# Delta-rule attention ahead of two expert layers: a new written order on every engine, and keys scaled after their transposition

## The chip, the cores and the metric

One Trainium2 chip, one of its cores. The metric is the device time of one execution of the whole program in microseconds (us), the median of several runs.

## What is computed

Three stages follow one another; the change touches only the first.

```
k_n = k / (norm(k) + 1e-6)                       # 4 batches x 8 heads, 768 positions, head size 48
for t in range(768):                             # each batch and head has a 48x48 state of its own
    y[t] = q[t] @ state
    v_old = k_n[t] @ state
    state += beta[t] * outer(k_n[t], v[t] - v_old)
x = y, heads side by side                        # 3072 tokens x 384
x = (s * relu(x @ w_in)**2 + b) @ w_out          # stage 2, hidden size 2048
out = gate * (relu(x @ w1[e]) @ w2[e])           # stage 3, the best of 8 experts for each token
```

## The kernel before

`delta_rule_attention` cuts the 768 positions into 6 chunks of 128 and the four batches into two halves. A **job** is one half in one chunk, (hf, c); there are 12. A job has two **groups**, i = 0 and 1, one batch of 8 heads each. Jobs of different halves share no state, so a job needs the state of the job two before it.

A job has two stages. **Prep** needs no state. GpSimd (POOL) squares the keys (L197), VectorE (DVE) and ScalarE (ACT) make the norm, POOL scales the keys by it (`kn`, L206) and those by beta (`kb`, L209). TensorE (PE) transposes `kn`, `kb` and `q` (L591), ACT copies them out (L280), PE multiplies keys with keys and queries (L604), DVE masks the one product (`l_full`, L435), ACT copies the other (`p_T`, L289), `l_full` is split in a high and a low part (ACT L294, POOL L225), and a triangular system is inverted: 7 small steps (PE L630, each copied out by ACT or DVE), a transposition of the off-diagonal blocks (L613), 4 large and 3 cross-block steps (PE L643 and L654, ACT L309, DVE L467 in turn). **Solve** reads the state (L663) and makes 6 rounds of: correction (PE L684), copy (ACT L315), gather (PE L697), residual (DVE L488). The last correction adds the sum of five deltas (L680); then come the old part of the output (L707), the change of the state (L716), the new part of the output (L726), the copy of the output (ACT L327) and its store.

The order is written out by hand, once for each engine, in a function `phase(prep, solve, ...)`. A phase interleaves the prep of one job with the solve of the job before it. Engines run their lists strictly in order and meet at semaphores. One phase stands ahead of a hardware loop, the loop `Fori(0, NC - 1)` holds two phases and turns 5 times, two phases stand behind it. In each list the two groups of a step stand next to each other:

```
            def delta_out(hf, c, it):
                for i in range(HG):
                    act.wait_ge(sh[hf]["d_mm"], HG * REFINE * c + HG * it + i + 1)
```

The PSUM banks `prep_bank` 0 to 3 serve the transposes, the products, the small and large steps (banks 0 and 1) and the off-diagonal transposes (2 and 3); `solve_bank` 0 to 3 serve the sums, outputs (0 and 1), deltas and state changes (2 and 3). SyncE (SP) issues all loads and stores from one queue: per job 2 loads of k, 4 of q, 2 of v and 4 stores.

## Time and profile before

| | us |
|---|---|
| median of 3 runs (lowest, highest) | 1202.07 (1200.33, 1203.25) |
| the profiled execution: its time | 1200.15 |
| its span, first to last instruction | 1198.4 |
| busy: PE, DVE, ACT, POOL | 1071.3, 602.5, 506.8, 368.6 |
| first DMA of stage 2 issued by SP, the end of attention | 490.1 |

The profiled execution's time is its span and 1.75 us around it. "Issue" as the cause of idle time means that the engine waited for nothing that the profile shows. A matmul's end is modelled, so that the gaps between matmuls are the sure part. An f32 matmul leaves two records, so that x16 are 8 instructions.

### The profile page before, as it was taken

The numbers are of one execution on the slowest core, as the hardware profiler recorded it, in microseconds if no ns is written. First come the engines' busy times: TensorE is split into PE (matmuls) and PEld (weight loads), VectorE is DVE, ScalarE is ACT, GpSimd is POOL, SyncE is SP. The second block draws the span as 40 slices with busy tenths as digits, with TensorE's granted clock in tenths as the row PEclk, the third lists the DMA queues.
The fourth block names the chain that finished last, engine by engine and source line by source line (L and its number), as shares of the span: only waits on it lengthen the run. The fifth ranks groups of instructions, "written<-read, shape, count | busy, mean of one in ns | idle before, by whom it ended". The sixth has DMA issues, their size and how long they took to land. (4 is left out here: it accounts for less than half of the span.)

```text
span 1198.4 us, 28627 instructions
## 1 busy us (share of the span) xinstructions
PE 1071.3 (89%) x11094; PEld 914.7 (76%) x11094; DVE 602.5 (50%) x1051; ACT 506.8 (42%) x1031; POOL 368.6 (31%) x309
## 2 busy tenths in 40 slices
PE   3897988897889889599999999999997499999997
PEld 3786877786778877478788787878785389888887
DVE  5656554565546655454434344343534654455555
ACT  3554554555545554344334243333332343333333
POOL 6534352444344430100505032040501622122222
PEclk9798888898989899799999999999997699999999
DMA  7021122112320200520101010000000704444333
GB/s 122 2 56 36 23 55 55 37 21 55 55 55 4 55 15 16 176 102 1 53 0 53 0 53 0 26 27 0 26 0 27 238 28 156 158 158 158 115 103 124
DMA packets 122322, 73.08 MB, mean 61 GB/s; under 512 B 77646, under 2 KB 112982, under 8 KB 122230
## 3 DMA queue, kind: packets, MB, share of 16 engines
q1 hardware_dynamic: 119830, 66.97, 20.5%
q10 hardware_dynamic: 2400, 4.72, 1.0%
q8 instruction: 78, 1.28, 0.5%
q14 instruction: 14, 0.11, 0.0%
HBM read 56.73 MB, written 14.94 MB: 60 GB/s over the span
## 5 line engine op out<-in xcount | busy, mean ns | idle before, releaser
L1045 DVE SCALAR_TENSOR_TENSOR m_act_r<-m_act_r,m_sb_col 128x512 f32<-128x512 f32 x96 | 84.0, 875 | 144.2 <-ACT m_act_r L972 144.2
L1363 POOL TENSOR_TENSOR e_w_lo<-e_w_raw,e_w_hi 128x384 fp32r<-128x384 f32 x64 | 72.7, 1145 | 176.7 <-ACT e_w_hi L1385 176.7
L1090 PE MATMUL m_hid<-m_x_hi,m_w_hi 128*128 128x512 f32 x288 | 113.6, 394 | 4.3 <-DVE m_x_lo L1033 4.3
L972 ACT ACTIVATE m_act_r<-m_hid 128x512 f32<-128x512 f32 x96 | 57.1, 595 | 142.0 <-PE m_hid L1090 140.2
L488 DVE TENSOR_TENSOR a_resid_b<-a_vb,a_solve 128x384 bf16<-128x384 f32 x144 | 75.7, 551 | 80.5 <-PE a_solve L663 64.0
L1048 DVE SCALAR_TENSOR_TENSOR m_g_lo<-m_act_r,m_sb_col,m_g_hi 128x512 fp32r<-128x512 f32 x96 | 75.5, 786 | 76.0 <-ACT m_g_hi L975 76.0
L1090 PE MATMUL m_out<-m_g_hi,m_w_hi 128*128 128x512 f32 x288 | 112.9, 392 | 0.8 <-DVE m_g_lo L1048 0.7
L1090 PE MATMUL m_hid<-m_x_lo,m_w_hi 128*128 128x512 f32 x288 | 113.1, 393 | 0.0
L1090 PE MATMUL m_hid<-m_x_hi,m_w_lo 128*128 128x512 f32 x288 | 113.1, 393 | 0.0
L975 ACT ACTIVATE m_g_hi<-m_act_r,m_sb_col 128x512 fp32r<-128x512 f32 x96 | 69.5, 724 | 102.6 <-DVE m_act_r L1045 102.6
L1090 PE MATMUL m_out<-m_g_lo,m_w_hi 128*128 128x512 f32 x288 | 112.2, 389 | 0.0
L1090 PE MATMUL m_out<-m_g_hi,m_w_lo 128*128 128x512 f32 x288 | 112.2, 389 | 0.0
L920 POOL TENSOR_TENSOR m_sq<-m_x_f 128x512 f32<-128x512 f32 x15 | 15.2, 1041 | 283.2 <-ACT m_x_f L982 283.2
L225 POOL TENSOR_TENSOR a_l_lo<-a_l_full,a_l_hi 128x1024 f16<-128x1024 f32 x24 | 56.0, 2335 | 107.6 <-ACT a_l_hi L294 107.6
L1432 DVE SCALAR_TENSOR_TENSOR e_h_lo<-e_bank,e_h_hi 128x512 fp32r<-128x512 f32 x56 | 38.4, 689 | 100.5 <-ACT e_h_hi L1398 100.5
L1398 ACT ACTIVATE e_h_hi<-e_bank 128x512 fp32r<-128x512 f32 x56 | 33.3, 597 | 129.1 <-PE e_bank L1462 129.1
L1462 PE MATMUL e_bank<-e_x_hi,e_w_hi 128*128 128x512 f32 x168 | 67.0, 399 | 16.2 <-POOL e_w_lo L1363 10.8
L697 PE MATMUL a_solve<-a_delta,a_l_hi 128*128 128x48 bf16 x960 | 61.9, 189 | 19.8 <-ACT a_delta L315 19.3
L1462 PE MATMUL e_bank<-e_w_hi,e_h_hi 128*128 128x384 f32 x224 | 76.0, 339 | 2.0 <-DVE e_h_lo L1432 2.0
L1462 PE MATMUL e_bank<-e_w_hi,e_h_lo 128*128 128x384 f32 x224 | 76.2, 340 | 0.0
L1462 PE MATMUL e_bank<-e_w_lo,e_h_hi 128*128 128x384 f32 x224 | 75.8, 338 | 0.0
L697 PEld LDWEIGHTS a_solve<-a_delta,a_l_hi 128*128 128x128 f16 x960 | 55.4, 99 | 25.3 <-ACT a_delta L315 25.1
(226 smaller groups left out, 2578.4 us busy)
## 6 DMA issues: line engine op xcount, KB each, us to landing
e_w_raw<-in_moe_w_dram SPq DMA_DIRECT2D x64, 384.0 KB, 7.0
e_x_raw<-x2T_scratch SPq DMA_DIRECT2D x8, 768.0 KB, 4.5
out_dram<-e_acc SPq DMA_DIRECT2D x7, 768.0 KB, 3.6
a_k_raw<-in_k_dram SPq DMA_DIRECT2D x24, 192.0 KB, 3.7
a_q_raw<-in_q_dram SPq DMA_DIRECT2D x48, 96.0 KB, 3.2
a_v_raw<-in_v_dram SPq DMA_DIRECT2D x24, 192.0 KB, 3.7
xT_scratch<-a_y_T SPq DMA_DIRECT2D x48, 96.0 KB, 2.0
m_x_raw<-xT_scratch SPq DMA_DIRECT2D x6, 768.0 KB, 4.4
```

Of the source, the lines that this page charges most:

```text
L225: nc.gpsimd.tensor_tensor(l_lo[:, gs(HG * hf + i), :], l_full[:, i, :, :], l_hi[:, gs(HG * hf + i), :], ALU.subtract).then_inc(sh[hf]["l_l ...
L488: nc.vector.tensor_tensor(split(resid_b, g), split(vb, g), sum_bank(i)[:, :, :, 0:D] .rearrange("c p r d -> c r p d"), ALU.subtract).then_ ...
L697: last = nc.tensor.matmul(sum_bank(i)[:, h % HP, half(h), 0:D], part[:, g * H + h, :], delta[:, it, g * H + h, :], start=False, stop=True, ...
L972: nc.scalar.activation(act_r[:, f % RING, :], hid[f % RING][:, :], ACT.Relu).then_inc(s["relu_ready"], 1)
L975: nc.scalar.activation(g_hi[:, f % RING, :], act_r[:, f % RING, :], ACT.Identity, bias=sb_col[:, 1:2]).then_inc(s["g_hi_ready"], 1)
L1045: nc.vector.scalar_tensor_tensor(out=r, in0=r, scalar=sb_col[:, 0:1], in1=r, op0=ALU.mult, op1=ALU.mult).then_inc(s["sq_ready"], 1)
L1048: nc.vector.scalar_tensor_tensor(out=g_lo[:, f % RING, :], in0=r, scalar=sb_col[:, 1:2], in1=f32(g_hi[:, f % RING, :]), op0=ALU.add, op1=A ...
L1090: i = nc.tensor.matmul(o, a, b, start=first and n == 0, stop=last and n == len(pairs) - 1)
L1363: nc.gpsimd.tensor_tensor(w1_lo[:, :, c], w1_raw[:, :, c], f32(w1_hi[:, :, c]), ALU.subtract).then_inc(s["w1_lo_ready"], 1)
L1398: nc.scalar.activation(h_hi[:, f % RING, :], hid[f % RING][:, :], ACT.Relu).then_inc(s["h_hi_ready"], 1)
L1432: nc.vector.scalar_tensor_tensor(out=h_lo[:, f % RING, :], in0=hid[f % RING][:, :], scalar=0.0, in1=f32(h_hi[:, f % RING, :]), op0=ALU.max ...
L1462: i = nc.tensor.matmul(o, a, b, start=first and n == 0, stop=last and n == len(pairs) - 1)
```

## The change

All twelve jobs compute what they did. What differs:

- **Three jobs in a phase.** `phase(prep, solve, following)` also holds the transposes and key products of the following job, and the first correction and gather of the prep job. A phase(None, None, (0, 0)) is added in front.
- **Groups a round apart.** Each step takes one group, and the lists of PE, ACT and DVE place group 1 of the solve about one round behind group 0. `sum_of_deltas` is a step of its own, ahead of the last residual's correction.
- **Keys.** `kb` and its transposes are gone. POOL scales keys into a buffer `kx` of its own for the transposition, and once more into `kn` for the state change. The transposed keys `kT` are multiplied on POOL by `b_rows`, beta spread over 64 partitions, into `kbqT`; `b_rows` comes by 4 new DMAs per job. The transposes use banks 2, 3, 0, 1 in this order.
- **Semaphores** count jobs, or jobs of one group, by `count(name, job, k, back)`. SP issues the loads of a job in the order q, k, v, beta, and one phase further ahead of the stores.

```diff
-        kb = sb("a_kb", [C, N, DP], F32)
+        kx = sb("a_kx", [C, HG * H, DP], F32)
...
+        b_rows = sb("a_b_rows", [C, N // 2, C], F32)
...
+        jobs_before = dict(norm_step=1, vb=2, kb=2, trans_mm=1, l_lo=1, off_out=1, large_out=1, rb=2, kv_mm=2, state=2, y_out=1)
...
+        def count(name, job, k, back=0):
+
+
+            per = by_job[name] if name in by_job else by_group[name]
+            hf, c = job
+            return 2 * per * c + per * (hf - back + jobs_before.get(name, 0)) + k
...
+        trans_bank = lambda n: prep_bank[(2, 3, 0, 1)[n]]
...
+            def load_b(hf, c):
+                for b in range(HG * hf, HG * hf + HG):
+                    for r in range(2):
+                        sp.dma_start(b_rows[DP * r:DP * r + DP, gp2(b), :],
+                                     beta[b, r * HP:(r + 1) * HP, bass.ds(c * C, C)].unsqueeze(0)
+                                     .to_broadcast([DP, HP, C])).then_inc(sh[hf]["b_in"], 16)
+
             def load_next(hf, c):
-                sp.wait_ge(sh[hf]["keys_ready"], 2 * HG * c + 2 * HG - 1)
+                sp.wait_ge(sj["trans_mm"], count("trans_mm", (hf, c), 4))
+                load_q(hf, c + 1)
+                for i in range(HG):
+                    sp.wait_ge(sg["kn"][i], count("kn", (hf, c), 1))
                 load_k(hf, c + 1)
-                sp.wait_ge(sh[hf]["trans_out"], 3 * HG * (c + 1))
-                load_q(hf, c + 1)
-                sp.wait_ge(sh[hf]["vb_ready"], c + 1)
+                for i in range(HG):
+                    sp.wait_ge(sg["kb"][i], count("kb", (hf, c), 1))
+                sp.wait_ge(sj["vb"], count("vb", (hf, c), 1))
                 load_v(hf, c + 1)
+                load_b(hf, c + 1)
...
+            load_next(0, 0)
+            with sp.Fori(0, NC - 2) as c:
+                load_next(1, c)
                 store_y(0, c)
-                load_next(1, c)
+                load_next(0, c + 1)
                 store_y(1, c)
+            load_next(1, NC - 2)
+            store_y(0, NC - 2)
+            store_y(1, NC - 2)
...
+            def square(job):
+                if job:
+                    hf, c = job
+                    gp.wait_ge(sh[hf]["k_in"], 16 * HG * (c + 1))
+                    gp.wait_ge(sj["norm_step"], count("norm_step", job, 1, 1))
+                    nc.gpsimd.tensor_tensor(ksq[:, :, :], k_raw[:, hs(hf), :], k_raw[:, hs(hf), :], ALU.mult
+                                            ).then_inc(sj["squared"], 1)
+
+            def keys_to_transpose(job, i):
+                if job:
+                    hf, c = job
+                    gp.wait_ge(sj["norm_step"], count("norm_step", job, 3))
+                    gp.wait_ge(sj["trans_mm"], count("trans_mm", job, 2 * i + 1, 1))
+                    nc.gpsimd.tensor_tensor(paired(kx, i), split(k_raw, HG * hf + i), per_head(rnorm, HG * hf + i), ALU.mult
+                                            ).then_inc(sg["kx"][i], 1)
+
+            def keys_to_keep(job, i):
+                if job:
+                    hf, c = job
+                    gp.wait_ge(sj["norm_step"], count("norm_step", job, 3))
+                    gp.wait_ge(sg["kv_mm"][i], count("kv_mm", job, 1, 2))
+                    nc.gpsimd.tensor_tensor(paired(kn, HG * hf + i), split(k_raw, HG * hf + i),
+                                            per_head(rnorm, HG * hf + i), ALU.mult).then_inc(sg["kn"][i], 1)
+
+            def scaled_keys(job, i):
+                if job:
+                    hf, c = job
+                    gp.wait_ge(sh[hf]["b_in"], 32 * HG * (c + 1))
+                    gp.wait_ge(sj["trans_out"], count("trans_out", job, 2 * i + 1))
+                    nc.gpsimd.tensor_tensor(kbqT[:, gp2(HG * hf + i), 0, :], kT[:, gp2(HG * hf + i), :],
+                                            b_rows[:, gp2(HG * hf + i), :], ALU.mult).then_inc(sg["kb"][i], 1)
...
+            def phase(prep, solve, following):
+                square(following)
+                masked_scores(solve, 0)
+                keys_to_transpose(prep, 1)
+                scaled_keys(prep, 0)
+                keys_to_keep(prep, 0)
+                keys_to_keep(prep, 1)
+                scaled_keys(prep, 1)
+                low_part(prep, 1)
+                scaled_values(prep)
+                low_part(prep, 0)
+                unit_diagonal(prep, 0)
+                keys_to_transpose(following, 0)
+                masked_scores(solve, 1)
+                unit_diagonal(prep, 1)
...
+            def phase(prep, solve, following):
+                scores(prep, 1, 0, 0)
+                scores(prep, 1, 1, 1)
+                delta_out(solve, 0, 1)
+                scores(prep, 1, 1, 0)
+                high_part(prep, 1)
+                small_out(prep, 0)
+                delta_out(solve, 1, 0)
+                small_out(prep, 1)
+                delta_out(solve, 0, 2)
+                small_out(prep, 2)
+                small_out(prep, 3)
+                root(following)
+                delta_out(solve, 1, 1)
...
+                large_out(prep, 1, 2)
+                update_out(solve, 1)
+                result_out(solve, 0)
+                transposed(following, 0)
+                large_out(prep, 0, 3)
+                large_out(prep, 1, 3)
+                transposed(following, 1)
+                transposed(following, 2)
+                transposed(following, 3)
+                scores(following, 0, 0, 1)
+                scores(following, 0, 0, 0)
+                scores(following, 0, 1, 1)
+                delta_out(prep, 0, 0)
+                high_part(following, 0)
+                scores(following, 0, 1, 0)
+                result_out(solve, 1)
+                scores(following, 1, 0, 1)
...
+            def phase(prep, solve, following):
+                masked(prep, 0, 0, 1)
+                masked(prep, 0, 1, 0)
+                masked(prep, 0, 1, 1)
+                sum_squares(following)
+                residual(solve, 0, 1)
+                small_blocks(prep, 0)
+                masked(prep, 1, 0, 0)
+                masked(prep, 1, 0, 1)
+                masked(prep, 1, 1, 0)
+                masked(prep, 1, 1, 1)
+                residual(solve, 1, 0)
...
+                complement(prep, 1, 0)
+                complement(prep, 0, 1)
+                complement(prep, 1, 1)
+                residual(solve, 1, 5)
+                complement(prep, 0, 2)
+                complement(prep, 1, 2)
+                large_spread(prep, 0)
+                new_state(solve, 1)
+                new_state(solve, 0)
+                residual(prep, 0, 0)
+                large_spread(prep, 1)
+                masked(following, 0, 0, 0)
...
+            def phase(prep, solve, following):
+                correction(solve, 0, 1)
+                state_read(solve, 1)
+                gather(solve, 0, 1)
+                small_step(prep, 0, 0)
+                correction(solve, 1, 0)
+                small_step(prep, 0, 1)
+                correction(solve, 0, 2)
+                gather(solve, 1, 0)
+                small_step(prep, 0, 2)
+                small_step(prep, 1, 0)
+                gather(solve, 0, 2)
+                small_step(prep, 0, 3)
+                correction(solve, 1, 1)
+                small_step(prep, 1, 1)
...
+                gather(solve, 0, 4)
+                across_blocks(prep, 0, 0)
+                correction(solve, 1, 3)
+                sum_of_deltas(solve, 0)
+                large_step(prep, 1, 0)
+                gather(solve, 1, 3)
+                old_output(solve, 0)
+                across_blocks(prep, 1, 0)
+                correction(solve, 1, 4)
+                large_step(prep, 0, 1)
+                transposes(following, 0)
+                large_step(prep, 1, 1)
+                gather(solve, 1, 4)
+                correction(solve, 0, 5)
+                across_blocks(prep, 0, 1)
+                across_blocks(prep, 1, 1)
+                sum_of_deltas(solve, 1)
+                large_step(prep, 0, 2)
+                large_step(prep, 1, 2)
+                new_output(solve, 0)
+                across_blocks(prep, 0, 2)
+                correction(solve, 1, 5)
+                across_blocks(prep, 1, 2)
+                transposes(following, 1)
+                old_output(solve, 1)
+                large_step(prep, 0, 3)
+                large_step(prep, 1, 3)
+                state_change(solve, 0)
+                state_change(solve, 1)
+                transposes(following, 2)
+                state_read(prep, 0)
+                transposes(following, 3)
+                key_products(following, 0, 0)
+                key_products(following, 0, 1)
+                correction(prep, 0, 0)
+                new_output(solve, 1)
+                gather(prep, 0, 0)
+                key_products(following, 1, 0)
+                key_products(following, 1, 1)
```

The order of PE where one job's large steps end and the next job's products begin. `a_w_large` and `a_t_large` are the large and cross-block steps, `a_kn`, `a_kb`, `a_kx` and `a_q_raw` are transposed, `a_kbqT,a_kT` is the key product, `a_state,a_kbqT` the state's read. Before:

```order
L643 MATMUL a_prep<-a_w_large,a_t_small_x 128x32 x7
L591 MATMUL a_prep<-a_ident,a_kn 128x128 [waits a_large_ready_1,a_keys_ready_0]
L591 MATMUL a_prep<-a_ident,a_kb 128x128 [waits a_large_ready_1,a_keys_ready_0]
L591 MATMUL a_prep<-a_ident,a_q_raw 128x128 [waits a_l_off_ready_1,a_q_in_0]
L591 MATMUL a_prep<-a_ident,a_kn 128x128 [waits a_l_off_ready_1,a_keys_ready_0]
L591 MATMUL a_prep<-a_ident,a_kb 128x128 [waits a_trans_out_0]
L591 MATMUL a_prep<-a_ident,a_q_raw 128x128 [waits a_trans_out_0]
L663 MATMUL a_solve<-a_state,a_kbqT 128x128 [waits a_y_out_0]
L604 MATMUL a_prep<-a_kbqT,a_kT 128x256 [waits a_trans_out_0]
```

Now (the first transposes of `a_kx` and of `a_q_raw` stand further up, among the large steps):

```order
L749 MATMUL a_prep<-a_w_large,a_t_small_x 128x32 [waits a_w_out_1]
L835 MATMUL a_solve<-a_u,a_kn 64x48 [waits a_kn_0,a_d_out_0]
L835 MATMUL a_solve<-a_u,a_kn 64x48 [waits a_kn_1,a_d_out_1]
L687 MATMUL a_prep<-a_ident,a_kx 128x128 [waits a_large_out_0]
L773 MATMUL a_solve<-a_state,a_kbqT 128x128 [waits a_y_out_0,a_kb_0,a_state_0]
L687 MATMUL a_prep<-a_ident,a_q_raw 128x128 [waits a_large_out_1]
L705 MATMUL a_prep<-a_kbqT,a_kT 128x256 [waits a_trans_out,a_kb_0]
L705 MATMUL a_prep<-a_kbqT,a_kT 128x256 [waits a_large_out_0,a_large_out_1,a_trans_out,a_kb_0]
L790 MATMUL a_solve<-a_resid_b,a_l_small 128x48 [waits a_state_0,a_large_x_0,a_rb_0]
L848 MATMUL a_solve<-a_p_T,a_u 64x128 [waits a_p_ready_1,a_d_out_1]
```

The transposes, which stood in one block, are spread, the state change moved behind the large steps, and solve steps stand behind the products.

The order of POOL from the norm of a job (`a_norm_step`) to its scaled keys. Before:

```order
L206 TENSOR_TENSOR a_kn<-a_k_raw,a_rnorm 128x2x4x48 [waits a_kv_mm_1,a_b_copied_1,a_norm_step_1]
L209 TENSOR_TENSOR a_kb<-a_kn,a_b_now 128x2x4x48 [waits a_keys_ready_1]
L206 TENSOR_TENSOR a_kn<-a_k_raw,a_rnorm 128x2x4x48
```

Now:

```order
L246 TENSOR_TENSOR a_kx<-a_k_raw,a_rnorm 128x2x4x48 [waits a_trans_mm]
L287 AFFINE_SELECT a_p_T<-a_p_T 128x1024
L296 AFFINE_SELECT a_l_hi<-a_l_hi 128x1024 [waits a_l_offT_1,a_made]
L237 REGISTER_ALU [waits a_k_in_1]
L238 TENSOR_TENSOR a_ksq<-a_k_raw 128x768 [waits a_norm_step]
L287 AFFINE_SELECT a_p_T<-a_p_T 128x1024
L245 REGISTER_ALU [waits a_norm_step]
L246 TENSOR_TENSOR a_kx<-a_k_raw,a_rnorm 128x2x4x48 [waits a_trans_mm]
L262 TENSOR_TENSOR a_kbqT<-a_kT,a_b_rows 128x4x128 [waits a_trans_out,a_b_in_0]
```

Between the first scaled keys and the keys times beta stand six operations, one of them waiting for the load of the keys of the job after.

## Rows read from the trace of the kernel before

**Rows 1.** By stretch: length, busy PE, PEld, DVE, ACT, POOL, granted clock, DMA.
```profile
0.00:41.87 41.87, 20.48 (x316) 17.63 (x317) 22.69 (x47) 15.84 (x35) 27.22 (x36) 0.83 0.55 88
...
198.40:235.80 37.40, 33.80 (x673) 30.05 (x673) 20.02 (x48) 19.97 (x48) 15.97 (x12) 0.91 0.15 29
235.80:277.00 41.20, 33.96 (x673) 30.16 (x673) 22.44 (x51) 20.40 (x49) 15.96 (x12) 0.87 0.30 56
...
434.00:468.00 34.00, 30.70 (x670) 26.91 (x669) 20.42 (x46) 18.14 (x44) 9.79 (x6) 1.00 0.06 14
468.00:490.00 22.00, 16.43 (x349) 13.50 (x348) 7.81 (x16) 7.08 (x14) 0.00 (x0) 1.00 0.09 19
```

**Rows 2.** Who waited for whom, 198.8 to 277.3 us: total, times, longest.
```profile
POOL a_kn L206 <- PE a_solve L716: 17.6, 2, 8.9
...
PE a_prep L591 <- issue: 8.0, 2, 4.0
...
PE a_solve L697 <- ACT a_delta L315: 3.5, 2, 1.8
```

**Rows 3.** PE in order of time: start, duration, what, [idle before].
```profile
239.22 0.60 PE L591 MATMUL a_prep<-a_ident,a_kb 128*128 128x128 f32 x4
239.65 0.60 PE L591 MATMUL a_prep<-a_ident,a_q_raw 128*128 128x128 f32 x4
...
250.41 0.20 PE L697 MATMUL a_solve<-a_delta,a_l_hi 128*128 128x48 bf16 x1 [1.76 <-ACT a_delta L315]
...
260.92 2.03 PE L707 MATMUL a_solve<-a_kbqT,a_state 128*128 128x128 f32 x16
...
272.25 0.70 PE L643 MATMUL a_prep<-a_w_large,a_t_small_x 128*128 128x32 f16 x16 [0.18 <-DVE a_w_large L467]
276.95 1.11 PE L591 MATMUL a_prep<-a_ident,a_kn 128*128 128x128 f32 x4 [4.00 <-issue]
```

**Rows 4.** Stretches of 2 us around the wait at 248 us, columns as in Rows 1.
```profile
248.00:250.00 2.00, 0.56 (x16) 0.34 (x11) 1.48 (x4) 1.42 (x3) 0.77 (x1) 1.00 0.00 0
...
254.00:256.00 2.00, 2.00 (x47) 2.00 (x45) 1.69 (x4) 1.09 (x3) 2.00 (x3) 0.50 0.00 0
```

**Rows 5.** Groups of one form, 198.8 to 277.3 us: count, busy, mean ns.
```profile
L294 ACT ACTIVATE a_l_hi<-a_l_full 128x1024 f16<-128x1024 f32 x4 | 4.3, 1063 | 0.0
...
L441 DVE TENSOR_TENSOR a_l_small<-a_l_hi,a_minus_small_h 128x1024 f16<-128x1024 f16 x4 | 2.7, 686 | 1.1 <-ACT a_l_hi L294 1.1
...
L206 POOL TENSOR_TENSOR a_kn<-a_k_raw,a_rnorm 128x384 f32<-128x384 f32 x4 | 3.3, 828 | 17.6 <-PE a_solve L716 17.6
...
L229 POOL TENSOR_SCALAR_AFFINE_SELECT a_p_T<-a_p_T 128x1024 f32<-128x1024 f32 x4 | 6.2, 1540 | 0.0
...
L236 POOL TENSOR_SCALAR_AFFINE_SELECT a_l_hi<-a_l_hi 128x1024 f16<-128x1024 f16 x4 | 4.3, 1087 | 0.0
...
L197 POOL TENSOR_TENSOR a_ksq<-a_k_raw 128x768 f32<-128x768 f32 x3 | 4.4, 1466 | 16.8 <-DMA a_k_raw<-in_k_dram 16.8
```

**Rows 6.** The page's group of stage 2 nearest to the new beta product.
```profile
L920 POOL TENSOR_TENSOR m_sq<-m_x_f 128x512 f32<-128x512 f32 x15 | 15.2, 1041 | 283.2 <-ACT m_x_f L982 283.2
```

**Rows 7.** SP in order of time: issue of four loads of q.
```profile
273.20 2.92 SPq L132 DMA_DIRECT2D a_q_raw<-in_q_dram  x4
```

**Rows 8.** ACT in the last solve, nothing else running: two rounds and the output.
```profile
470.95 0.49 ACT L315 ACTIVATE a_delta<-a_solve 128x384 bf16<-128x384 f32 x1 [1.03 <-PE a_solve L684]
...
473.13 0.49 ACT L315 ACTIVATE a_delta<-a_solve 128x384 bf16<-128x384 f32 x1 [1.03 <-PE a_solve L684]
...
478.15 0.49 ACT L315 ACTIVATE a_delta<-a_solve 128x384 bf16<-128x384 f32 x1 [0.17 <-PE a_solve L684]
...
486.40 0.60 ACT L327 ACTIVATE a_y_T<-a_solve 128x512 f32<-128x512 f32 x1 [0.28 <-PE a_solve L726]
```

**Rows 9.** DVE and POOL in order of time, beside and apart.
```profile
23.60 3.98 DVE L441 TENSOR_TENSOR a_l_small<-a_l_hi,a_minus_small_h 128x1024 f16<-128x1024 f16 x2
...
24.91 2.12 POOL L225 TENSOR_TENSOR a_l_lo<-a_l_full,a_l_hi 128x1024 f16<-128x1024 f32 x1 [0.42 <-ACT a_l_hi L294]
```

## What the change was predicted to do

> **What bounds the kernel now.** I read the busy time by stretch first. Stages 2 and 3 run the same instructions before and after, so only the first 490.1 us can move. Attention is a fill of 41.9 us, ten phases in the loop, one two-sided phase behind it and a solve alone, 34.0 and 22.0 us [rows 1]. The phases come in pairs: 37.4 us without and 41.2 us with the loop's branch back, 39.2 on the mean. Only PE is near its limit: 33.8 us busy in a phase; DVE 20.0 to 22.4, ACT 20.0 to 20.4 and POOL 16.0 wait about half of the time. So the questions are where PE stands idle, and at what clock it works.
>
> The waits and PE's order in time answer the first. Of the 78.4 us of a pair PE is idle 10.6. One piece is the branch back: 4.0 us with no releaser, four times in the run [rows 2, 3]; the wait view over 78.5 us catches two of them at its edges. Most of the rest is head-of-line waiting: gather 0 waits 1.76 us for a delta behind `high_part` on ACT [rows 3], 3.5 us in a pair for this pair of lines alone [rows 2]. The other engines' longer waits, such as POOL's 8.9 us for the state change, cost nothing themselves.
>
> The clock answers the second. The granted clock is 0.91 in the phase of 37.4 us [rows 1], so for 2 x 0.09 x 37.4 = 6.7 us it was at its lower level, 1.2 in place of 2.4 GHz. It fell after PE had been busy only 0.56 of 2 us: from 1.00 to 0.50 six us later [rows 4]. The other dip follows the waits of the large steps or the branch back, and the first transposes run into it.
>
> **The work that is left for PE.** 33.8 us busy, less the half of 6.7 us that the full clock would save, is 30.4. The change takes out 8 of the 24 transposes of a phase. Four take 0.43 us from start to start at the full clock [rows 3], so 0.9 us goes: **29.5 us of PE work per phase**. PE gets nothing new. ACT loses two copies of `kbqT`. DVE keeps its 20 us. POOL loses four products with beta on 128x384, and gets two more scalings of 0.83 us [rows 5] for two of these; its two new products on 128x512 take some 1.04 us each, the nearest row [rows 6]: about 18.3 us in all. No engine but PE can bind by its work.
>
> **The new order, walked through** with these durations and each list's waits. I take T = 0 at the first product of a job. Products, masks and copies of group 0 are over by 3.0, but ACT has a delta and `high_part` ahead of its last copy, so products (1, 1) start at 4.65 and end at 5.6. The small steps can begin at 7.5, when the four masks of group 1 and ACT's copies are over. The second has to wait for `high_part` (1.06 us [rows 5]) and `small_out` behind it: PE idle 0.8 us, the largest hole that I find outside the branch. From there both groups and both jobs feed PE in turn: a solve round needs 2.2 us (two deltas of the lone solve stand 2.18 apart, both groups in it [rows 8]), and five rounds have 25 us; a small round needs some 0.75. What was a block of transposes with ACT and DVE idle is hidden among the large steps. Idle in sum: **1.3 us** a phase.
>
> **The clock.** With the holes this small, one of the two dips should go. I leave 3.4 us at the lower level in each phase, a cost of 1.7. That is a choice: none would be 0, both dips 3.4.
>
> **Period.** 29.5 + 1.3 + 1.7 = 32.5 us, against 37.4.
>
> **The branch back** stays on PE's path, four times 4.0 us, now between products (1, 1) and the correction behind them. DVE and ACT use it for masks and copies (-0.7 us), and the clock falls in it (+1.7): 5.0 each, **20 us**. Bounds: 3.3 each if the clock were down anyway, 5.7 if nothing is used. The branches of the other engines have no row of their own: before, they fell into PE's 4.0 us and the transposes behind it. On POOL this is the cover that goes; what it costs there is in the second rival.
>
> **Fill and end.** The fill now also holds the transposes and first products of job 1: 41.9 + 1.5 = 43.4 us to T of job 1. Four small DMAs for beta stand before the keys of job 1 on SP, 2.9 us by the row of the four for q [rows 7]; POOL squares these keys before it scales group 1 of job 0. Before, it squared them only behind the scaled keys and values of job 0; POOL has the scaling of group 0 to do meanwhile, so I put nothing here; without that cover up to 2.9. From T of job 11 on: a phase without the next job's products and transposes, 29 us, then four more rounds and a bit at 2.2 (11 us), then from the last delta to the copied output 8.8 (478.15 to 486.99 [rows 8]) and the last store's 3, less 1 for what already ran: 51.
>
> **The sum.** 43.4 + 10 x 32.5 + 20 + 51 = 439.4 against 490.1: 50.7 us less. The profiled execution took 1200.15, so 1149.5; that execution is 1.9 us below the median of 1202.07, which I leave in the range. **Forecast 1149 us**; its own range is 1132 to 1165 (period 31 to 34).
>
> **POOL's chain** is what could break this. From a job's norm to its first keys times beta POOL has `kx` 0.83, the mask of `p_T` 1.54, the unit diagonal 1.09, the square 1.47, a second mask 1.54, `kx` 0.83 and the product 1.04 [rows 5, 6]: 8.3 us, 9 with gaps. PE does in this time two outputs, two sums, the state change and most large steps; nearly the same list ran from 260.92 to 272.9 before [rows 3], 12 us, and three groups of transposes and a read of the state come on top, one output goes. So 3 us of slack are left. Square waits for the keys of the job after: SP issues them behind the stores, at about T + 10, they land at T + 15 and are wanted at T + 23. SP's four new DMAs make its list about 11 us of 32 per job.
>
> **A rule on ports.** Two `l_small` products on DVE took 3.98 us with POOL's `l_lo` of 2.12 beside them [rows 9]; the mean of one is 0.69 [rows 5]. By the Trainium skill (GPSIMD Engine Reference, Key points) GpSimd shares its SBUF interfaces with VectorE and contends with vector instructions that have two SBUF inputs; the trace agrees in these rows. By the rule each overlap of the eight such DVE operations of a phase with POOL would delay one of them: at most 5.5 us on engines with 11 to spare, and in the walk two overlaps, at `kb`, that add 1 us to the period and 10 to the time. I keep it in the range.
>
> **The rivals.**
> 1. *The walk's ideal*: the clock stays up and nothing stands still. Period 30.8, branches 3.3: 43.4 + 308 + 13 + 48 = 412, a time of 1122. For it speaks the last two-sided phase, at 1.00 throughout [rows 1]. Against: four strict lists of 50 to 70 steps, and every step of mine at its mean. Chance 0.12.
> 2. *A late link*: `kb`, or one of the steps behind `high_part`, is late by 3 to 5 us in every phase. POOL's branch back and the port would be enough to use up the 3 us of slack. Period 36: 474 in all, 1184. Chance 0.18.
> 3. *The gain does not come*: the branch grows with the idle time taken elsewhere, period near 39 with it. 1200. Chance 0.03.
> 4. *Slower, by the clock*: many short holes between groups of matmuls keep the clock down. With mean clock m a phase takes 29.5 / m + 1.3, plus 2.0 for its share of the branch. It decides from m = 0.82, where this is 39.2; at 0.78 it is 41.1, at ten phases 1219. For it: the clock did fall after short waits [rows 4], and the new lists wait at more places. Against: it stayed at 1.00 through the whole last two-sided phase, with 3.3 us of idle time in 34.0 [rows 1]. Chance 0.05. The Trainium skill (TensorE: Matmul & The Clock Gate, A second HAM failure mode: psum-queue depth-cycling) tells of a kernel whose short idles between groups of matmuls made the clock swing between its levels and cost throughput; by that rule this rival is the outcome, while the rows of that phase speak against it.
>
> **How the numbers follow.** Forecast 0.62. It, the ideal and the late link are faster: 0.92; the third rival is no change, and the fourth slower. A measurement of this kernel can tell about 0.2%, 2.4 us. The range takes the forecast, most of the ideal and most of the late link: 1120 to 1186.
>
> **What would show it.** Right: stores of y 32 to 33 us apart (pairs of 69 rather than 78.4), PE busy above 90% of a phase, granted clock 0.93 or more outside the branch, idle before the transposes gone, a gap of 4 us without releaser after the products of group 1, the new POOL product starting before PE waits for it. A wait of the products for POOL of more than 1 us shows rival 2; a granted clock below 0.85 rival 4. Wrong at the root would be a period above 37 at a clock above 0.9: then the order itself costs more in head-of-line waits than my walk finds.

## The result, and the profile after

| | before | after |
|---|---|---|
| median of 4 runs each, side by side (lowest, highest), us | 1201.39 (1200.33, 1203.25) | 1159.32 (1156.81, 1161.08) |
| the profiled execution: time, span, us | 1200.15, 1198.4 | 1159.56, 1157.8 |
| first DMA of stage 2, us | 490.1 | 451.1 |

The ratio is 0.9647, 95% interval 0.9624 to 0.9669. The forecast was 1149, its own range 1132 to 1165: right in sign and roughly in size, 10 us too fast. Attention became 39.0 us shorter, where 50.7 had been forecast. The rest of the program took 708.5 us in the profiled execution and 710.0 before, so attention missed its forecast by 11.7 us and the whole by 10.

One phase without a branch back, and two with one, cut at the reciprocal of the norm on DVE (one for each job), answer to [rows 1]. The columns are the same: length, busy PE, PEld, DVE, ACT, POOL, granted clock, DMA. After:

```profile
208.32:242.03 33.71, 30.96 (x668) 28.01 (x665) 25.14 (x49) 19.16 (x47) 18.78 (x14) 0.90 0.31 65
...
99.98:137.71 37.73, 33.52 (x667) 30.65 (x665) 24.15 (x50) 19.63 (x48) 18.77 (x14) 0.77 0.28 59
172.02:208.32 36.30, 31.31 (x672) 28.11 (x671) 25.05 (x50) 19.77 (x47) 18.78 (x14) 0.91 0.30 61
```

The phase of 37.4 us before lasts 33.7. PE's own work fell as planned, but the clock is at 0.90, where it had been at 0.91, and DVE is 25.1 us busy, where it had been at 20.0 to 22.4 (21.2 to 21.3 in the loop, at this same cut), though the change gives it nothing new to do. That was the odd number. PE's waits in the first of these stretches (total, times, longest) are two:

```profile
PE a_solve L790 <- DVE a_resid_b L586: 1.3, 1, 1.3
PE a_prep L731 <- DVE a_l_small L526: 1.2, 1, 1.2
```

The holes before the transposes and behind `high_part` of [rows 3] are gone, and both new ones end with DVE. DVE and POOL in order of time (start, duration) show what DVE did there:

```profile
224.39 0.68 DVE L526 TENSOR_TENSOR a_l_small<-a_l_hi,a_minus_small_h 128x1024 f16<-128x1024 f16 x1
...
228.12 2.56 DVE L526 TENSOR_TENSOR a_l_small<-a_l_hi,a_minus_small_h 128x1024 f16<-128x1024 f16 x1
230.61 1.96 DVE L534 TENSOR_TENSOR a_t_small_x<-a_l_hi,a_upper_off_h 128x1024 f16<-128x1024 f16 x1
232.49 0.54 DVE L586 TENSOR_TENSOR a_resid_b<-a_vb,a_solve 128x384 bf16<-128x384 f32 x1
```
```profile
228.01 2.13 POOL L281 TENSOR_TENSOR a_l_lo<-a_l_full,a_l_hi 128x1024 f16<-128x1024 f32 x1 [6.89 <-ACT a_l_hi L361]
230.09 1.92 POOL L272 TENSOR_TENSOR a_vb<-a_v_raw,a_b_now 128x768 f32<-128x768 f32 x1
231.98 2.58 POOL L281 TENSOR_TENSOR a_l_lo<-a_l_full,a_l_hi 128x1024 f16<-128x1024 f32 x1
```

One event, `high_part(1)` on ACT, releases `low_part(1)` on POOL and `small_blocks(1)` on DVE (`l_small`; `t_small_x` from `l_hi` is `off_blocks`). POOL is first by 0.1 us. The same DVE instruction that takes 0.68 us at 224.39 then takes 2.56 and ends 0.5 us after POOL's; the next one begins beside `vb` and takes 1.96, where it needs 0.69 alone. PE waits for `l_small`, and again for the residual queued behind the two.

The kernel before had the same pair behind the same event, and there DVE was first:

```profile
250.01 0.69 DVE L441 TENSOR_TENSOR a_l_small<-a_l_hi,a_minus_small_h 128x1024 f16<-128x1024 f16 x1 [0.53 <-ACT a_l_hi L294]
250.12 2.58 POOL L225 TENSOR_TENSOR a_l_lo<-a_l_full,a_l_hi 128x1024 f16<-128x1024 f32 x1 [1.35 <-ACT a_l_hi L294]
```

So it was in all eleven jobs after the first: `l_small` of group 1 at 0.69 us, and POOL, for which PE did not wait, held to 2.58. In the new list of DVE two residuals stand ahead of `small_blocks(prep, 1)`, and DVE comes to it without idle time, 0.1 us behind POOL. The change did not create the collision, it turned the order round. (Whether the other order in DVE's list would have been enough, no run tells.)

Then the clock falls. PE's stretches of 2 us after the waits, to be read as [rows 4]:

```profile
230.00:232.00 2.00, 1.02 (x34) 0.93 (x34) 2.00 (x2) 0.21 (x2) 2.00 (x3) 1.00 0.82 146
232.00:234.00 2.00, 0.92 (x21) 0.92 (x22) 1.75 (x5) 0.49 (x3) 2.00 (x2) 0.59 0.90 169
234.00:236.00 2.00, 2.00 (x49) 2.00 (x48) 1.34 (x3) 0.74 (x3) 2.00 (x2) 0.50 0.98 206
236.00:238.00 2.00, 2.00 (x65) 2.00 (x62) 1.33 (x4) 1.45 (x4) 0.06 (x1) 0.50 0.58 160
238.00:240.00 2.00, 2.00 (x54) 2.00 (x52) 1.01 (x3) 0.98 (x2) 0.00 (x0) 0.71 0.18 50
```

PE is about half busy in the first two stretches. The clock falls in the second (0.59) and comes back in the fifth (0.71): in sum 6.8 us at its lower level, 1.2 GHz. So the theory after the result: **the port that POOL and DVE share costs two waits and a clock dip in each phase**. The rival: the two waits belong to the chain of small steps, and DVE's long instructions only fill time in which it would wait anyway.

### The profile page after: what moved, and what is told of

Its sections match the earlier page's. It is cut to its first block and busy times, and to the rows that moved or that the text cites. A ratio compares the mean times of both kernels' runs of the same rounds, so it can differ in the third digit from the quotient of the medians.

```text
span 1157.8 us, 28648 instructions
## 1 busy us (share of the span) xinstructions
PE 1044.8 (90%) x10998; PEld 898.0 (78%) x10998; DVE 640.2 (55%) x1051; ACT 496.4 (43%) x1007; POOL 403.1 (35%) x333
## 3 DMA queue, kind: packets, MB, share of 16 engines
q8 instruction: 78, 1.28, 0.5%
## 5 line engine op out<-in xcount | busy, mean ns | idle before, releaser
L586 DVE TENSOR_TENSOR a_resid_b<-a_vb,a_solve 128x384 bf16<-128x384 f32 x144 | 78.2, 550 | 53.3 <-PE a_solve L813 30.2
L388 ACT ACTIVATE a_delta<-a_solve 128x384 bf16<-128x384 f32 x120 | 58.9, 491 | 75.8 <-PE a_solve L790 75.1
L1523 ACT ACTIVATE e_h_hi<-e_bank 128x512 fp32r<-128x512 f32 x56 | 33.2, 597 | 128.9 <-PE e_bank L1587 128.9
L790 PE MATMUL a_solve<-a_resid_b,a_l_small 128*128 128x48 bf16 x1152 | 58.2, 193 | 29.2 <-DVE a_resid_b L586 16.4
L1587 PE MATMUL e_bank<-e_x_hi,e_w_hi 128*128 128x512 f32 x168 | 66.9, 398 | 16.6 <-POOL e_w_lo L1488 11.2
```

The source lines that it names most:

```text
L388: nc.scalar.activation(delta[:, it, gs(HG * hf + i), :], heads(d_bank(i)[:, 0:H * D], D), ACT.Copy).then_inc(sg["d_out"][i], 1)
L586: nc.vector.tensor_tensor(split(resid_b, g), split(vb, g), sum_bank(i)[:, :, :, 0:D] .rearrange("c p r d -> c r p d"), ALU.subtract).then_ ...
L790: last = nc.tensor.matmul(d_bank(i)[:, h * D:(h + 1) * D], t_large_x[:, g * H + h, :], resid_b[:, g * H + h, :], start=not final, stop=Tru ...
L1587: i = nc.tensor.matmul(o, a, b, start=first and n == 0, stop=last and n == len(pairs) - 1)
```

## The experiments

The kernel before ran beside each group of runs, at 1201.8, 1199.4 and 1200.3 us. "The change" is the kernel after, at 1159.3.

**1. Keep POOL away from the start of the small steps** (`lo_wait`). One wait is added in `low_part`:

```diff
                     gp.wait_ge(sg["p_out"][i], count("p_out", job, 4))
+                    if i == 1:
+                        gp.wait_ge(sg["l_offT"][0], count("l_offT", job, 1))
```

> POOL's low part of group 1 waits until VectorE has made the blocks of both groups' start (small blocks of group 1, transposed blocks of group 0); nothing else changes. Port theory: the 2.56 us of the small blocks beside that low part fall to 0.7, and the 1.96 us of the off blocks stay near 2 only as far as other POOL work lies beside them; TensorE's waits of 1.2 and 1.3 us after them go and with them the stretch at half clock, so a phase gets 2 to 4 us shorter, ten times: 1120 to 1140 us. Rival (the waits come from the order of the small chain itself, and the overlap only fills idle time of VectorE): within 3 us of 1159. Second rival (POOL's chain, begun 2 us later, makes something else late): slower than 1162 us.

Measured: **1126.1 us** (1125.4 to 1126.8), ratio to before 0.9376 [0.9358, 0.9395], 33.2 us less than the change. A phase without a branch:

```profile
192.65:222.79 30.14, 29.14 (x666) 25.97 (x665) 23.57 (x49) 18.94 (x47) 18.31 (x14) 1.00 0.36 74
```

In the same place the two DVE instructions are back at their own length, and the clock stays at 1.00:

```profile
212.49 0.69 DVE L528 TENSOR_TENSOR a_l_small<-a_l_hi,a_minus_small_h 128x1024 f16<-128x1024 f16 x1
213.09 0.69 DVE L536 TENSOR_TENSOR a_t_small_x<-a_l_hi,a_upper_off_h 128x1024 f16<-128x1024 f16 x1
```

A wait *added* on an engine that had 6.9 us idle just before made the kernel 2.9% faster. By itself this doesn't yet prove the port: everything behind `low_part` on POOL also moved. So:

**2. Put the overlap back, and only it** (`lo_dummy`). As `lo_wait`, with this ahead of the new wait:

```diff
+                        nc.gpsimd.tensor_tensor(spare[:, :, :], l_full[:, i, :, :], l_hi[:, gs(HG * hf + i), :], ALU.subtract)
```

> lo_wait, and in the place where the low part stood POOL does the same subtraction into a spare buffer that nobody reads: the order and every wait of lo_wait stay, only the overlap is put back (one more POOL instruction of 2.1 us in each of twelve phases). Port theory: the small blocks of group 1 take 2.5 us again instead of 0.69, TensorE waits for them again, and the time is back at 1150 to 1165 us. Rival (lo_wait gained because the low part, or what follows it on POOL, came later, whatever lies beside the small blocks): 1126 us, at most 3 more.

Measured: 1147.4 us (1146.2 to 1148.0). Nobody reads `spare`, yet 21.3 of the 33.2 us are lost again:

```profile
223.32 2.56 DVE L530 TENSOR_TENSOR a_l_small<-a_l_hi,a_minus_small_h 128x1024 f16<-128x1024 f16 x1
225.81 0.68 DVE L538 TENSOR_TENSOR a_t_small_x<-a_l_hi,a_upper_off_h 128x1024 f16<-128x1024 f16 x1
```
```profile
223.20 2.13 POOL L283 TENSOR_TENSOR a_spare<-a_l_full,a_l_hi 128x1024 f16<-128x1024 f32 x1 [6.88 <-ACT a_l_hi L365]
226.56 2.13 POOL L285 TENSOR_TENSOR a_l_lo<-a_l_full,a_l_hi 128x1024 f16<-128x1024 f32 x1 [1.23 <-DVE a_t_small_x L538]
```

The rival falls: there is no data, no wait and no order between the spare subtraction and the small blocks, and they are held by it. The expectation's lower end, 1150, was missed by 2.6 us, and the rows say why. POOL is free again at 225.3, so only the first of the two DVE instructions is held (2.56, then 0.68; in the change 2.56, then 1.96). Over the loop PE waits for `l_small` as in the change (6.9 us in 7 times; 6.3 in 6), but no longer for the residual (11.2 us in 9 times in the change).

**3. Does POOL's operation matter?** (`lo_dummy1`). The spare work is one tiny subtraction and two selections on one input:

```diff
+                        for n in range(2):
+                            nc.gpsimd.affine_select(out=spare[n][:, :, :], in_=ones[:, :].unsqueeze(1).to_broadcast([C, H, C]),
+                                                    compare_op=ALU.not_equal, fill=1.0, base=0,
+                                                    pattern=[[0, H], [-1, C]], channel_multiplier=1)
```

> As lo_dummy, but POOL's spare work in that place is two selections with one input tensor (and one tiny subtraction), also about 2.2 us. If any work of POOL holds up VectorE's two-input instructions: as lo_dummy. If only POOL's two-input work does: the small blocks stay at 0.69 us and the time at 1126 us, at most 3 more.

Measured: 1143.5 us (1142.7 to 1144.8), neither of the two expectations to the letter. The small blocks stayed near 0.69, as the second had it, but the time went up, as the first had it:

```profile
221.36 0.68 DVE L536 TENSOR_TENSOR a_l_small<-a_l_hi,a_minus_small_h 128x1024 f16<-128x1024 f16 x1
221.96 1.57 DVE L544 TENSOR_TENSOR a_t_small_x<-a_l_hi,a_upper_off_h 128x1024 f16<-128x1024 f16 x1
...
224.96 2.17 DVE L544 TENSOR_TENSOR a_t_small_x<-a_l_hi,a_upper_off_h 128x1024 f16<-128x1024 f16 x1
```
```profile
221.40 3.09 POOL L287 TENSOR_SCALAR_AFFINE_SELECT a_spare<-a_ones 128x1024 f16<-128x1024 f32 x2
224.46 2.12 POOL L291 TENSOR_TENSOR a_l_lo<-a_l_full,a_l_hi 128x1024 f16<-128x1024 f32 x1
```

The small blocks began at 221.36 and the selections at 221.40: now DVE was first by 0.04 us, and POOL was held (3.09 us for two selections of 1.09). The next DVE instruction lost its turn and took 1.57. So a selection with one input holds as well; who comes first decides. PE's waits moved with it: over the loop none to speak of for `l_small` (0.2 us), but 8.9 us in 9 times for the blocks that `small_spread` makes and 5.2 in 6 for copies of the small steps, both DVE's.

**4. Empty another stretch of POOL** (`lo_calm`): as `lo_wait`, and `scaled_values(prep)` after `unit_diagonal(prep, 0)`.

```diff
                 low_part(prep, 1)
-                scaled_values(prep)
                 low_part(prep, 0)
                 unit_diagonal(prep, 0)
+                scaled_values(prep)
```

> As lo_wait, and the scaled values come after the unit diagonal of group 0, in the stretch in which POOL was idle (236 to 242 us in the trace of the change). Port theory: the overlap with the off blocks shrinks as well, so at most 1 us per phase below lo_wait, that is 0 to 10 us faster than lo_wait. Rival: the same as lo_wait within 3 us.

Measured: 1126.7 us (1123.8 to 1128.5), the same as `lo_wait`. PE's waits for the spread blocks of group 0 (`small_spread` on DVE, between the small and the large steps) shrank (2.9 us in 5, from 6.0 us in 7, over the loop), and nothing came of it while the branch was there. With the branch gone it is another matter (run 8).

**5. The branch back** (`unroll_pe`): PE's loop over the chunks alone is written out. **6.** (`wait_unroll`): the same on `lo_wait`. **7.** (`before_unroll`): the same on the kernel before.

```diff
-            with pe.Fori(0, NC - 1) as c:
+            for c in range(NC - 1):
```

> TensorE's own loop over the chunks is written out, so it has no branch; the other engines keep theirs. If the four stalls of 2.6 to 3.3 us at TensorE's branch are on the path, each is worth itself and part of the stretch at half clock behind it: 10 to 20 us, 1139 to 1149 us. Rival: all engines branch at about the same time, TensorE would then wait for another engine's branch instead, and the time stays within 4 us of 1159.

> lo_wait and TensorE's loop written out. In the order of the change writing it out gave 11.4 us. If the two costs are apart from one another: 1114 to 1117 us. If part of the 11.4 us was the half clock that the port's waits left behind: 1117 to 1122 us. If they share one stretch: 1126 us.

> The kernel before with TensorE's loop over the chunks written out and nothing else. The prediction put a branch back at 5.0 us, four times, the same in both kernels; in the change writing it out gave 11.4 us, without the port's waits 15.5. If the branch is worth 4.0 to 5.0 here too: 1181 to 1186 us. If the old order hides part of it: 1186 to 1198 us.

Measured: `unroll_pe` 1147.9 us (1147.0 to 1149.9), 11.4 less than the change. `wait_unroll` **1110.6 us** (1108.4 to 1112.2), 15.5 less than `lo_wait` and 3.4 below the lowest value expected. `before_unroll` 1184.6 us (1177.8 to 1189.4), ratio 0.9891 [0.9855, 0.9927], some 16 less than before, less certain than the other two. So each branch costs some 4 us with its clock dip, in the old order and in the undisturbed new one, and 2.9 in the change. There the port takes some of it back: in the change the branch's gap covers the wait for `l_small` (6.3 us in 6 times over the loop), and without the branch it comes in every phase (11.1 in 9), 4.8 us more. Apart from this no wait takes the branch's place, though the other engines keep their loops in these runs. In `wait_unroll` all phases are alike:

```profile
95.64:125.71 30.07, 28.87 (x669) 26.00 (x668) 23.51 (x49) 19.08 (x47) 18.33 (x14) 1.00 0.33 69
125.71:155.88 30.17, 28.84 (x669) 25.98 (x668) 23.58 (x50) 19.02 (x47) 18.33 (x14) 1.00 0.35 75
```

**8. Both together** (`calm_unroll`): `lo_calm` with PE's loop written out.

> wait_unroll with the scaled values after the unit diagonal of group 0. wait_unroll still waits 1.1 us in most phases for the spread blocks of group 0, which took 2.3 us beside POOL's second low part. If POOL's shorter chain ends that overlap in part: 1 us less in ten phases, 1100 to 1106 us. If it only shifts it, as lo_calm against lo_wait (1126.7 and 1126.1): 1108 to 1113 us.

Measured: **1106.5 us** (1104.8 to 1107.3), ratio to before 0.9224 [0.9205, 0.9244], 4.1 under `wait_unroll` and just outside either expectation. The spread blocks of group 0 and 1 take 0.88 us on the mean:

```profile
L555 DVE TENSOR_TENSOR a_t_small_x<-a_t_small,a_small_blk_h 128x1024 f16<-128x1024 f16 x20 | 17.7, 884 | 0.0
```

In `wait_unroll` it was 1.52, and PE's waits for them went from 10.4 us in 12 times to 4.7 in 10. It is the best version of this study, 53 us faster than the change and 94 than the kernel before.

**9. The clock by itself** (`filler`): the change with its overlap, and spare multiplications in front of both waits.

```diff
+            def filler(job, times):
...
+                    for _ in range(times):
+                        nc.tensor.matmul(prep_bank[3][:, 0:128], ident_h[:, :], ident_h[:, :], start=True, stop=True,
+                                         skip_group_check=True)
...
                 small_step(prep, 0, 2)
+                filler(prep, 16)
                 small_step(prep, 1, 0)
...
                 small_step(prep, 0, 3)
+                filler(prep, 16)
                 correction(solve, 1, 1)
```

> The change as it is, overlap and all, with 16 spare multiplications of 128x128 into a free bank just ahead of each of the two places where TensorE waits (blocks of group 1, residual of group 1); nobody reads them. VectorE's delay stays, so what moves is the granted clock alone. A phase without a branch lasted 33.7 us in the change and 30.1 to 30.2 without the overlap; its two waits are 2.5 us. If the rest is the half clock that follows the waits, the spare work gives back 1 to 2 us per phase: 1137 to 1149 us. If the clock has nothing to do with the waits, the spare work costs what of it lies outside them: 1159 to 1170 us.

Measured: 1151.9 us (1148.2 to 1153.2), 7.4 less than the change, short of the 10 to 22 expected. A phase without a branch:

```profile
206.03:238.34 32.31, 31.27 (x701) 28.01 (x700) 25.11 (x50) 19.34 (x48) 18.78 (x14) 1.00 0.32 68
```

DVE is as slow as in the change (25.11 us, the small blocks at 2.57), but the clock stays at 1.00 in all five phases without a branch that lie whole in the loop, and they last 31.8 to 32.4 us in place of 33.7 to 34.3. Phase by phase that is 1.4 to 2.3 us less, 1.9 on the mean. So of the 3.8 us between the change (34.0 on the mean) and an undisturbed phase (30.2), half is the clock and the rest the waits. The four phases with a branch, on the other hand, got longer (37.4 to 38.4 us against 35.5 to 37.7), which took back about half of it. The one of 38.4 us has 5.1 us of idle time of PE without a releaser, where a branch alone leaves 2.6 to 3.3 in the change; why is open.

**10. The order by itself** (`old_load`): the new order, each group's keys transposed twice and their bank copied twice, the second time into a spare buffer. **11.** (`wait_old_load`): the same on `lo_wait`. **12. The keys by themselves** (`old_order`): the kernel before, with its old lists, and `kbqT` made by POOL from `kT` and beta rows.

```diff
-                    for p in range(HP):
+                    for p in [0, 1, 2, 3] * (1 if n % 2 else 2):
...
+                    if n % 2 == 0:
+                        nc.scalar.activation(spare[n // 2][:, :, :], heads(trans_bank(n)[:, :], C), ACT.Copy)
```
```diff
-                for n, src in enumerate((kn, kb, q_raw)):
-                    j = 3 * i + n
+                for n, src in enumerate((kn, q_raw)):
+                    j = 2 * i + n
...
-                    nc.gpsimd.tensor_tensor(paired(kb, g), paired(kn, g), per_head(b_now, g), ALU.mult
+                    gp.wait_ge(sh[hf]["trans_out"], 2 * HG * c + 2 * i + 1)
+                    nc.gpsimd.tensor_tensor(kbqT[:, gp2(g), 0, :], kT[:, gp2(g), :], b_rows[:, gp2(g), :], ALU.mult
```

> The new order with the old load of TensorE and ScalarE: each group's keys are transposed twice, and ScalarE copies that bank twice (once into a spare buffer); 8 more transposes and 2 more copies of 0.6 us in every phase. It parts the order from the keys. If TensorE bounds the phases: 0.8 to 2.5 us per phase more, 1168 to 1187 us, so that 14 to 33 of the 42 us won belong to the order. If the order had won nothing and the lighter load everything: near 1200 us. If the transposes lie in time in which TensorE waits anyway: within 4 us of 1159.

> lo_wait with the old load of TensorE and ScalarE (keys transposed twice, bank copied twice). With the port's waits gone the phases are bounded by TensorE's work alone: the 8 transposes cost what they last, 0.8 to 1.1 us per phase at full clock, 1135 to 1140 us. If the old load costs the 11.7 us of old_load again by the same path: 1138 us; if the transposes had lain in waits only: 1126 us; if they had been paid at half clock behind the port's waits, well under 11.7 us: 1130 to 1135 us.

> The kernel before with the new keys alone (POOL makes the scaled transposed keys from the transposed ones and beta rows, 8 transposes and 2 copies less per phase, everything else in its old order). The new order with the old load took 1171.0 and the change 1159.3, so the keys gave 11.7 there. If the keys give the same in either order: 1190 us. If, in the old order, the products now wait for transposed keys, ScalarE's copy and POOL in a row with nothing between: 1195 to 1215 us.

Measured, in us:

| | old load | new keys | the keys give |
|---|---|---|---|
| old order | 1200.3 | 1187.1 (1184.9 to 1191.4) | 13 |
| new order | 1171.0 (1169.7 to 1172.9) | 1159.3 | 12 |
| new order, `lo_wait` | 1141.4 (1138.4 to 1146.8) | 1126.1 | 15 |

`old_load` and `old_order` came near what was expected, `wait_old_load` 1.4 us above the highest value. The order gives 28 to 31 us (1187.1 to 1159.3; 1201.8 to 1171.0, each beside its own runs of before), the keys 12 to 15, with a wide spread for the 15. In total the two add up within 2 us.

They are not the same microseconds, though. In the undisturbed phases of `wait_old_load` the 8 transposes cost 0.91 us (31.09 us in four of five, against 30.18), just the 0.9 of the prediction. The rest of its 15 lies in the fifth (31.78, at a clock of 0.95), in the fill (1.9) and in the phases with a branch (35.5 against 34.1; two of them at a clock of 0.90, where `lo_wait` has 0.95). In the change itself the same transposes cost nothing in a phase without a branch (34.0 us in both, `old_load` at a clock of 0.90 to 0.95, the change at 0.85 to 0.90), 1.1 in one with a branch and 4.4 in the fill. In the old order it is 1.4 without a branch and 0.3 with one. So that 12, 13 and 15 lie so close is in part chance.

## Why the prediction was right in sign and too fast

By its own sum, 43.4 + 10 x 32.5 + 20 + 51 = 439.4. The trace has 45.1 + 348.4 + 57.6 = 451.1, cut at the first key products (45.14 and 393.52).

- **PE's work, right.** 29.5 us per phase; undisturbed it is 28.8 to 29.1 at a clock of 1.00, so 0.4 to 0.7 was too much. The transposes' 0.9 was measured as 0.91. (They leave one record each, not two as f32 products do; the prediction's four in 0.43 us were counted rightly.)
- **Idle time of the walk, right in size without the collision, but not in kind.** 1.3 us; `wait_unroll` has 1.0 to 1.3. Yet most of it is PE's wait for the spread blocks (10.4 us in 12 times over the loop), another hold by POOL, and not the walk's 0.8 for `high_part`; `calm_unroll` has 0.6 to 0.9. The holes that it named, before the transposes and behind `high_part`, are gone.
- **The port: the step that failed.** The prediction had the mechanism and even the pair of lines [rows 9], looked for overlaps "in the walk" and found two, at `kb`, 1 us per period, kept in the range only. Overlaps at `kb` do take place, but nobody waits there. The one that costs is at the start of the small steps, where one event releases both engines, so that they meet in every phase and not by chance (in the eleven jobs after the first `l_small` of group 1 took 2.5 to 2.6 us eight times and 1.6 to 1.9 three times, each of these behind a branch). It costs 3.8 us per phase without a branch (mean 34.0 us, against 30.2) and 33 us in all. The walk gave each step its own mean length, also where it had two engines with two-input instructions in the same microsecond. The price was wrong too: 5.5 us for eight overlaps is DVE's own 0.69 for each, but an instruction that comes second waits for the whole of the other, 1.9 us for `l_small` (2.56 in place of 0.68). The row at hand said so, 3.98 for two in place of 1.38. "Engines with 11 us to spare" was the wrong test: DVE still had 8.6 us idle in a phase, but none between `high_part` and the small steps.
- **The clock.** A cost of 1.7 per phase was a choice. The waits' dip costs 1.9 (run 9), so the size was right by luck, for a hole that the prediction did not know. Its working was not: it took half of the time at the lower level as the cost, 1.7 for 3.4 us. A clock of 0.90 over 33.7 us is 6.7 us at the lower level, which would be 3.4, while PE's busy time grew by 1.8 (30.96 against 29.14 in `lo_wait`). Without the holes nothing is left of it. The period came out at 34.0, not 32.5.
- **The branch, too dear in this order.** 5.0 each was put down. In the change a phase with one is 2.6 us longer (mean 36.5), writing it out gives 11.4 in four. The gap on PE is 2.6 to 3.3 us, in place of 4.0 to 4.2 before (why it is shorter, no run tells), and it covers the wait for `l_small`, as run 5 shows. In the undisturbed order a branch does cost 3.9. These 10 us balance most of the period's error, and the ten phases with their branches took 348.4 us, 345 forecast.
- **Fill,** 43.4 forecast, 45.1 found. The new DMAs were put at nothing; the 1.7 us are within their 2.9, but no run tells.
- **End: the second step that failed, and the larger part of the error,** 51 forecast, 57.6 found. `lo_wait` has 54.5 there (363.26 to 417.80), so 3.1 are the port once more. The rest is in the rounds of the lone solve, on ACT:

```profile
427.56 0.49 ACT L388 ACTIVATE a_delta<-a_solve 128x384 bf16<-128x384 f32 x1 [3.14 <-PE a_solve L790]
...
432.18 0.95 ACT L388 ACTIVATE a_delta<-a_solve 128x384 bf16<-128x384 f32 x2 [1.58 <-PE a_solve L790]
434.36 0.96 ACT L388 ACTIVATE a_delta<-a_solve 128x384 bf16<-128x384 f32 x2 [1.22 <-PE a_solve L790]
...
441.11 0.49 ACT L388 ACTIVATE a_delta<-a_solve 128x384 bf16<-128x384 f32 x1 [1.90 <-PE a_solve L790]
...
447.56 0.60 ACT L403 ACTIVATE a_y_T<-a_solve 128x512 f32<-128x512 f32 x1 [1.97 <-PE a_solve L848]
```

  A round is 2.18 us, as in [rows 8]. But the first starts 34.0 us after the products, not 29 (31.0 in `lo_wait`; these last 2.0 are open), and first to last delta is 13.6, not 11: group 1 runs two rounds behind, and its last two deltas stand alone. The output took 7.0, where 8.8 was put.
- **POOL's chain, right.** 8.3 to 9 us and 3 of slack (the sentence on POOL's work is off: two products with beta went, not four; it is 18.3 us busy in `lo_wait` all the same); from `kx` at 242.45 to the first product's end at 251.58 it is 9.1, with a 1.66 wait for ACT. PE's products follow at 253.60, 2 us later, and never wait for POOL in the loop. A mask cost 1.09 in place of 1.54 (the 1.54 was itself a hold, beside `off_blocks` in the kernel before), the new product 1.28 in place of 1.04.

```profile
250.30 1.28 POOL L262 TENSOR_TENSOR a_kbqT<-a_kT,a_b_rows 128x512 f32<-128x512 f32 x1 [1.66 <-ACT a_kT L345]
```

- **The rivals.** The *ideal* at 1122 did not come by the change, but it is what `lo_wait` reached, with one wait more. The *late link* is nearest to what went wrong: one of the steps behind `high_part`, but by 2 us and not 3 to 5. *No gain* and *slower by the clock* have nothing for them: the clock was at 0.85 to 0.90 in the phases without a branch, above the deciding 0.82, and the dips came from two waits of over 1 us, not from many short ones. One phase with a branch was at 0.77.
- Of the signs given, the stores' pairs are 70.5 us apart (69 forecast), PE is 92% busy, the gap behind the products of group 1 is there (2.6 to 3.3 us, not 4), and "granted clock 0.93 or more" failed. That last one pointed to the cause.

That 1149 came within 10 us is thus in part luck: branches 10 us too dear and work 4 to 7 us too much stood against a collision of 3.8 us in each phase.

## What to carry to other kernels

When two engines share a port, don't count their overlaps by chance: look for the one event that releases both, since they collide there every time, and ask who waits for the loser. The sign in a profile is an instruction with several lengths for the same shape, and the remedy may be a wait added to the engine with time to spare. Test it by putting the overlap back with work that nobody reads. And price a hole on TensorE with the clock dip behind it: here two waits of 2.5 us in sum brought 1.9 us more. And ask it of the kernel before as well: an overlap that costs nothing because the right engine is first can turn round with any new order.

## What the runs showed of the hardware

- **DVE instructions with two inputs in SBUF and POOL's instructions exclude one another for whole instructions.** `l_small` 0.68 us alone, 2.56 when POOL's subtraction of 2.13 began 0.1 us earlier; POOL's two selections 3.09 in place of 2.2 when DVE was first by 0.04 us. By the Trainium skill (SBUF — State Buffer, SBUF: two separate sides) the pair of ports is an exclusive lock, taken by whichever starts first for the whole instruction; the traces agree, though they show the exclusion and not the port itself. DVE instructions that read one operand from PSUM, as the residual, kept 0.54 to 0.56 us beside POOL, also as the rule has it.
- **A loop's branch on TensorE** stops it for 2.6 to 4.3 us in these kernels, before transposes as well as behind key products. Writing out a loop of five iterations on TensorE alone gave 11.4, 15.5 and some 16 us for four branches, up to 4 us each with the clock.
